# Convolution, matmul, rational function, matmul: whole-row loads, low parts of w_in on TensorE, shorter lags behind the first product

## The diff under test

Loads: the host lays x out as one row of 134 tokens per partition, the 6 ahead of it (zeros at a sequence's start) included, and w_in as [128, 2, 2048] with its lower 64 rows twice. So every window is one load of 128 rows, and w_in comes in four pieces of one load each. DVE's zeroing and the halo loads go. SyncE's order at the start is: taps 0, taps 1, window 0, w_in 0 and 1, window 1, w_in 2 and 3, then taps 2, taps 3, w_out.

Low parts of w_in: PE computes w_in - wi_hi into PSUM with an identity and a minus identity in fp32 (L723, L724 of the kernel after), and ScalarE copies it out as fp32r (L433). DVE does no part of it.

Convolution 1: DVE's share goes to POOL, which does all heads.

Lags: GATE_LAG 3 to 2, LAG 4 to 3, and ScalarE's step begins with logarithm and exponential of the group two before. The transposes of the first tile's successor are at q = 3 instead of 2 (FIRST_XT1).

```diff
-GATE_LAG = 3
-LAG = 4
+GATE_LAG = 2
+LAG = 3
-FIRST_XT1 = 2
+FIRST_XT1 = 3
...
-        DVE_HEADS = (22 * NH // 32, 12 * NH // 32)
+        DVE_HEADS = 22 * NH // 32
...
+            load_taps(0, 0)
+            load_taps(1, 1)
+            load_x(0, 0)
+            load_wi(0)
+            load_wi(1)
+            load_x(1, 1)
+            load_wi(2)
+            load_wi(3)
             sp.wait_ge(pre_sub, 1)
             load_taps(2, 0)
...
                 for n in range(CONV_STEPS):
-                    conv_step(s, n, s, s * CONV_STEPS, DVE_HEADS[s])
+                    conv_step(s, n, s, s * CONV_STEPS, DVE_HEADS if s == 0 else 0)
...
+            wi_hi_piece(0)
+            wi_hi_piece(1)
+            wi_lo_piece(0)
+            wi_hi_piece(2)
+            wi_lo_piece(1)
+            wi_hi_piece(3)
+            wi_lo_piece(2)
             hi_part1(0, 0, hps[:, BANK1, :])
             hi_part0(0, 0)
             act.wait_ge(pre_sub, 3)
             tap_exp(taps[0], pre_exp)
+            wi_lo_piece(3)
...
                 for q in range(GROUPS):
                     i = GROUPS * t + q
                     g = place(odd, q)
+                    if not first or q >= INVERT_LAG:
+                        def between():
+                            if taps_ahead and q == 3:
+                                act.wait_ge(sub_ready, t + 1)
+                                tap_exp(taps[1 - odd], exp_ready)
+
+                        invert(i - INVERT_LAG, t if q >= INVERT_LAG else t - 1, place(odd, q, INVERT_LAG), between)
...
                     if q == EVACUATE_AT and not first:
                         evacuate(t - 1, 1 - odd, stored_needed=not second)
-                    if not first or q >= INVERT_LAG:
-                        def between():
-                            if taps_ahead and q == 2:
-                                act.wait_ge(sub_ready, t + 1)
-                                tap_exp(taps[1 - odd], exp_ready)
-
-                        invert(i - INVERT_LAG, t if q >= INVERT_LAG else t - 1, place(odd, q, INVERT_LAG), between)
...
+            def wi_lo_piece(piece):
+
+                units = slice(piece * PIECE, (piece + 1) * PIECE)
+                pe.wait_ge(wi_hi_ready, piece + 1)
+                for n in range(2):
+                    pe.matmul(wi_lo_bank(piece, n), ident[:, :], wi_stage[:, n, units], start=True, stop=False)
+                    pe.matmul(wi_lo_bank(piece, n), minus_ident[:, :], wi_hi[:, n, units].bitcast(F32), start=False,
+                              stop=True).then_inc(wi_lo_in_psum, 1)
...
+            for piece in range(3):
+                wi_lo_piece(piece)
             pe.wait_ge(conv_steps, CONV_STEPS)
             pe.wait_ge(conv_by_dve, CONV_STEPS)
+            pe.wait_ge(wi_lo_ready, 2)
             transpose1(0, hps[:, BANK1, :])
             transpose0(0)
+            wi_lo_piece(3)
             tile(0, 0, first=True)
```

More of the change, by code:

```diff
@@ L239, in _, with load_wi @@
         def _(sp):
[L240 to L254, removed]
+            def load_wi(piece):
+                units = slice(piece * PIECE, (piece + 1) * PIECE)
+                sp.dma_start(wi_stage[:, :, units], w_in[:, :, units]).then_inc(wi_loaded[piece], 16)
@@ L268, in _ @@
[L268 to L274, removed]
             sp.wait_ge(pre_sub, 2)
             load_taps(3, 1)
+            sp.dma_start(wo[:, :, :], w_out.rearrange("(c p) d -> p c d", p=P)).then_inc(wo_loaded, 16)
@@ L535, in pre_softmax_end, with pre_conv @@
                                   ALU.mult).then_inc(pre_taps, 1)
-            def pre_conv(s):
-                count = DVE_HEADS[s]
-                cols = slice(0, count * HEAD_DIM)
-                done = s * CONV_STEPS
+            def pre_conv():
+                cols = slice(0, DVE_HEADS * HEAD_DIM)
                 def product(k):
-                    to = heads(dprod[k % 3]) if k else heads(conv[s])
-                    dve.tensor_tensor(to[:, 0:count, :], shifted(xwin[s], k)[:, 0:count, :],
-                                      tap(taps[s], k)[:, 0:count, :], ALU.mult).then_inc(conv_by_dve, 1)
-                dve.wait_ge(pre_taps, s + 1)
-                dve.wait_ge(x_loaded[s], after_dmas(s, s, HALO_DMAS))
+                    to = heads(dprod[k % 3]) if k else heads(conv[0])
+                    dve.tensor_tensor(to[:, 0:DVE_HEADS, :], shifted(xwin[0], k)[:, 0:DVE_HEADS, :],
+                                      tap(taps[0], k)[:, 0:DVE_HEADS, :], ALU.mult).then_inc(conv_by_dve, 1)
+                dve.wait_ge(pre_taps, 1)
+                dve.wait_ge(x_loaded[0], after_dmas(0, 0))
                 product(0)
@@ L677, in first_product @@
                     for m, (w, xt) in enumerate(terms):
-                        if very_first and n == 0 and m == 2:
+                        if first and q == 0 and n == 0 and m == 2:
                             pe.wait_ge(xt_lo_ready, 2)
@@ L717, in tile @@
                         transpose0(1 - odd)
-                    first_product(q, odd, first and q == 0)
+                    first_product(q, odd, first)
                     if first and q == LAG:
@@ L743, in _, with windows_of, stacked @@
                 back(TILES, TILES % 2, q)
-_INS = ["x", "weight_gen", "moe_w_in", "moe_w_out", "moe_a", "moe_b"]
+HALO_TOKENS = 6
+def windows_of(x):
+    B, S, D = x.shape
+    per_part = B * S // P
+    padded = np.zeros((B, S + HALO_TOKENS, D), x.dtype)
+    padded[:, HALO_TOKENS:] = x
+    rows = [padded[n, s:s + per_part + HALO_TOKENS] for n in range(B) for s in range(0, S, per_part)]
+    return np.stack(rows).reshape(P, (per_part + HALO_TOKENS) * D)
+def stacked(w_in):
+    return np.stack([w_in[0:P], np.concatenate([w_in[P:], w_in[P:]])], axis=1)
 def kernel(**inputs):
-    import numpy as np
     import concourse.bacc as bacc
```

113 lines of the change are left out of this document (52 added, 61 removed).

## The computation

```python
w = exp(weight_gen - max(weight_gen)); w = w / (sum(w) + 1e-9)     # 7 taps per token and head
y[b,s,h,:] = sum over k of w[b,s,h,k] * x_pad[b, s+k, h, :]         # causal, 6 zero tokens ahead of each sequence
h = y @ w_in                                                        # 192 -> 2048
g = (a0 + a1 h + a2 h^2 + a3 h^3) / (1 + |b0||h| + |b1| h^2 + 1e-6)
out = g @ w_out                                                     # 2048 -> 192
```

## Where the time went without the edit

| | us |
|---|---|
| median of 3 runs | 1386.74 (1386.43 to 1387.11) |
| the profiled execution | 1387.04 |
| its span, first to last instruction | 1385.2 |
| PE busy | 1308.2 (94%) |
| ScalarE (ACT) busy | 1256.8 (91%) |
| DVE busy | 1201.6 (87%) |
| POOL busy | 1035.9 (75%) |
| mean granted clock of TensorE | 0.991 of full speed |

### Its profile

How to read it: one execution, slowest core, us unless ns; L and a number is a source line. 1 busy time by engine, 2 the same in 40 slices (tenths; PEclk the granted TensorE clock), 3 DMA queues, 4 the chain that set the end, 5 groups by cost and what they waited for, 6 DMA issues and landing times.

```text
span 1385.2 us, 19121 instructions
## 1 busy us (share of the span) xinstructions
PE 1308.2 (94%) x6912; PEld 1176.5 (85%) x6912; DVE 1201.6 (87%) x841; ACT 1256.8 (91%) x1030; POOL 1035.9 (75%) x672
## 2 busy tenths in 40 slices
PE   0279999999999999999999999999999999999997
PEld 0268989989998988999888899999889899988987
DVE  2979898899899889989898998988999898898875
ACT  0379999999999999999999999999999999999995
POOL 0969887788788778878887888877788887787210
PEclk9989999999999999999999999999999999999998
DMA  2435455544544554554454455545445455533432
GB/s 90 126 92 135 97 120 125 125 91 111 127 103 114 131 120 89 120 119 111 111 134 111 92 125 111 120 111 134 99 95 134 105 119 118 130 80 80 102 73 65
DMA packets 35486, 152.21 MB, mean 110 GB/s; under 512 B 3992, under 2 KB 10260, under 8 KB 35472
## 3 DMA queue, kind: packets, MB, share of 16 engines
q0 software_dynamic: 18432, 100.67, 36.9%
q1 hardware_dynamic: 16752, 51.36, 11.1%
q10 hardware_dynamic: 288, 0.00, 0.0%
HBM read 38.78 MB, written 12.58 MB: 37 GB/s over the span
## 4 chain that ended last, share of the span: by engine, by line
PE 90%; DVE 3%; SPq 3%; ACT 2%; DMA 1%; issue 1%; DVEq 0%; ACTq 0%
PE ops L690 47%; PE hps L680 41%; SPq L245 1%; PE hps L658 1%; PE hps L665 1%; DMA num<-in_moe_w_in 1%; SPq L254 1%; DVE gate L607 1%; ACT den L474 1%; ACT num L482 1%; ACT beta L477 1%; DVE gate L545 0%; DVE num L623 0%; SPq L257 0%; ACT den L455 0%
## 5 line engine op out<-in xcount | busy, mean ns | idle before, releaser
L690 PE MATMUL ops<-wo,gate 128*128 128x192 f32 x4096 | 701.7, 327 | 4.4 <-DVE gate L607 3.5
L690 PEld LDWEIGHTS ops<-wo,gate 128*128 128x128 f32 x4096 | 675.6, 190 | 31.1 <-issue 12.5
L623 DVE TENSOR_TENSOR num<-num,hps 128x1536 f32<-128x1536 f32 (+1 forms) x192 | 301.5, 1570 | 129.1 <-ACT num L482 129.0
L331 POOL TENSOR_TENSOR conv<-conv,prod 128x768 f32<-128x768 f32 (+2 forms) x192 | 396.2, 2064 | 15.0
L607 DVE SCALAR_TENSOR_TENSOR gate<-num,coef,den 128x1536 f32<-128x1536 f32 (+1 forms) x192 | 402.4, 2096 | 2.3 <-issue 1.4
L327 POOL TENSOR_TENSOR prod<-xwin,taps 128x768 f32<-128x768 f32 (+2 forms) x192 | 334.2, 1740 | 3.4
L626 DVE SCALAR_TENSOR_TENSOR num<-num,coef,hps 128x1536 f32<-128x1536 f32 (+1 forms) x192 | 314.2, 1636 | 6.8
L482 ACT ACTIVATE num<-hps,coef 128x1536 f32<-128x1536 f32 (+1 forms) x192 | 287.0, 1495 | 0.0
L350 POOL DMA_DIRECT2D den<-beta x128 | 112.7, 881 | 228.2 <-ACT beta L477 220.2
L458 ACT ACTIVATE den<-den 128x1536 f32<-128x1536 f32 (+1 forms) x192 | 258.6, 1347 | 5.2
L455 ACT ACTIVATE den<-den 128x1536 f32<-128x1536 f32 (+1 forms) x192 | 259.6, 1352 | 0.0
(11 more groups left out here) (50 smaller groups left out, 725.9 us busy)
## 6 DMA issues: line engine op xcount, KB each, us to landing
den<-beta POOLq DMA_DIRECT2D x128, 768.0 KB, 5.8
xwin<-in_x SPq DMA_DIRECT2D x30, 960.0 KB
out<-out_sb SPq DMA_DIRECT2D x32, 384.0 KB, 5.2
taps_raw<-in_weight_gen SPq DMA_DIRECT2D x32, 112.0 KB, 4.8
wo<-in_moe_w_out SPq DMA_DIRECT2D x1, 1536.0 KB, 15.1
num<-in_moe_w_in SPq DMA_DIRECT2D x2, 512.0 KB, 6.5
num<-in_moe_w_in SPq DMA_DIRECT2D x4, 256.0 KB, 9.0
xwin<-in_x SPq DMA_DIRECT2D x1, 768.0 KB
```

The source lines that it names most:

```text
L331: pool.tensor_tensor(conv[parity][:, cols], conv[parity][:, cols], prod[k % 2][:, cols], ALU.add).then_inc(conv_steps, 1)
L623: dve.tensor_tensor(slot(num, g), slot(num, g), h_of(q), ALU.mult).then_inc(num2_ready, 1)
L690: last = pe.matmul(ops[:, j // 2, (j % 2) * D:(j % 2 + 1) * D], gate[:, g % GATE_RING, n * COLS + j * P:n * COLS + (j + 1) * P], wo[:, c, ...
```

## Measured

Run time went down by 1.8%.

The kernel after takes 1361.33 us (median of 4, 1359.48 to 1363.72), the kernel before 1386.59 beside it: a ratio of 0.9822 (95%: 0.981 to 0.9834), 25.3 us faster. Forecast: 1354.6, range 1350 to 1366. The profiled execution of after took 1363.72 with a span of 1361.9, the slowest of the four; the forecast's span was 1352.8, so this trace has 9.1 us to explain. The start gained less than reckoned, the end almost nothing, and the steady part, which "can only stay or get worse", got better.

What follows compares the result with a forecast made beforehand. It took TensorE's (PE's) work to bound the steady part, so gains come only at the ends: start 29.7 plus end 2.7 is 32.4 us, span 1385.2 to 1352.8, plus 1.84 around it 1354.6 us; range 1350 to 1366.

Steps and rivals of the forecast that it cites:

- can only stay or get worse: Steady part: the change adds no work to a tile, so no gain there; a tile stays at 40.6 us.
- part 1: Start: new loads, w_in low parts on PE, convolution 1 on POOL; start gain summed to 29.7 us.
- Landing near 7.3: Start: window 0 lands near 7.3 us, 1.21 MB at 306 GB/s from about 2.8; bounds 7 and 10.
- I take 23.5: Start: POOL's convolution 1 takes 23.5 us, ending at 45.0, 21.4 us earlier than before.
- Lands 5.8 later: Start: group 0's accumulate, issued at 45.0 us, lands 5.8 later, at 50.9.
- Gate 0 to 55.7, and PE's second product: Start: gate 0 is done at 55.7 us, then PE's second product of group 0 at half clock to 61.4.
- rival B: Steady part turns ScalarE-bound as logarithm 0 or 3 waits for its accumulate; break-even 1.05 us a tile; chance 0.09.
- the margin of 0.4 us: Steady part: accumulate lands at 7.9 us, logarithm 0 or 3 comes at 8.33; at worst -0.3.
- Since PE has no idle time to give back there: Steady part: reason why the new order's cost can't go below nothing; costed at nothing.
- F + 21.8: End: span ends 21.8 us after last first product's end F, against 27.1 before; 2.7 gained in all.
- up to 2.5 us: End: gain lost if the clock falls in the 2.4 us hole before second product 5.
- Rival A: Start gains less: late window, convolution 1 at 26 us, waits for convolution 2, half clock; 1363 us; chance 0.13.

Runs made afterwards that it cites:

- e5: Kernel after, with SyncE issuing each window load only once the accumulate of that tile's group 0 has landed: 1354.19 us.
- e4: Kernel after, with tile 0's ScalarE copy and DVE subtraction for tile 1's transposed second part ahead of logarithm 0 and gate 0: 1357.58 us.
- e1: Kernel after with its new start, but the lags, ScalarE order and first-transposes place of the kernel before: 1360.61 us.
- e3: Kernel before, with only ScalarE's copy of the output tile out of PSUM moved ahead of group 3's linear part: 1378.16 us.
- r_after: Kernel after run once more, unchanged, as reference on the same chip: 1359.24 us.
- e2: Kernel before, with only the new lags, ScalarE order and place of the first transposes: 1377.83 us.
- f1: Kernel after's start with the lags and ScalarE order of before, plus the output tile's copy moved earlier: 1351.02 us.
- e6: Kernel after with both the earlier copy and subtraction for tile 1's second part and the later window loads: 1352.91 us.
- e7: Kernel after with GATE_LAG 3 and LAG 4 again, ScalarE's step still beginning with the logarithm: 1362.43 us.
- f3: Kernel after with earlier copy and subtraction, later window loads, and three unused fp32 products in PE's last hole: 1351.92 us.

## Looking back

### Why the prediction came out as it did

The median lies inside the range, and "faster" was right. Point by point, in the profiled execution, against the forecast's span of 1352.8:

**The start, +10.5 us.** Tile 1's first group done at 90.6 and not 80.1. Four steps of part 1 are off:
- "Landing near 7.3": 9.34, since the DMA engines moved almost nothing before 5.5 us; 306 GB/s from 2.8 on was wrong twice, the start and the rate. The sum itself gives 2.8 + 4.0 = 6.8; the forecast does not say where the other 0.5 comes from. POOL began 1.9 late. The bounds, 7 and 10, held it.
- "I take 23.5" for convolution 1: 23.48 to 46.16, 22.7 with the gaps. The term that I called the one everything hangs on was 0.8 too long; the issue of the accumulate came 1.2 late in all.
- "Lands 5.8 later": 9.79, +4.0. I had the landing from the steady part of before, where the window load is issued 2.7 us ahead of the accumulate (514.23 and 516.91) and lands before it. At the start SyncE issues the load of window 3 at 46.25, 0.09 behind the accumulate at 46.16, both freed by the same last step of convolution 1. e5 shows the cost.
- "Gate 0 to 55.7, and PE's second product": the product also needs bank 0 of ops, in which the transposed x of tile 1 lies until DVE has subtracted it. With the lag of three that wait stands ahead of second product 0; I had it ahead of group 4, where it costs nothing. And ScalarE makes the copy for this only behind the logarithm that waits for the accumulate, and behind group 2. Gate 0 was ready at 60.9, PE began at 67.76. e4 shows it. Of the 12.1 us at the product's start, 12.9 at its end (it took 6.50, not 5.7), 2.4 were taken up by waits that I had counted behind it and that no longer came.

So the new head of ScalarE's step, which the forecast costed for the steady part alone, decided at the start: 5.2 us of late landing went straight into group 2, xt and gate 0. In e1 the same late landing, 11.0, cost 0.3.

**Tiles 1 to 3, +3.6.** From T2 to tile 5 it takes 124.7 us, where three tiles are 121.0. Three accumulates of group 0 or 3 land late: 9.17 us at 94.80, 0.3 behind a window load; 7.65 at 137.07, 2.0 behind one; and 7.97 at 158.44, with no window load within 19 us (what held that one up is open). PE waits three times, for 0.42 us at 183.93 and as the timeline of after shows:

```profile
112.22 4.14 PE L681 MATMUL ops<-wo,gate 128*128 128x192 f32 x24 [1.30 <-ACT out_sb L453]
...
122.32 0.51 PE L671 MATMUL hps<-xt_hi,wi_hi 128*128 128x512 f32 x1 [0.59 <-DVE num L615]
```

In the first of these the copy stands behind a logarithm that waited for its accumulate of 94.80 until 103.99. This is rival B's mechanism, transient: it was described right, with its place and its price, and I gave it to the steady part, where it is nearly absent. From 200 to 1300 us the list of waits of after has

```profile
ACT den L485 <- PE hps L671: 22.8, 29, 0.9
...
ACT den L459 <- DMA den<-beta: 0.6, 2, 0.4
```

0.6 us of waits for the accumulate: the margin of 0.4 us worked out from the earlier trace rows held, and ScalarE's wait for PE shrank from the 38.2 of the earlier trace rows.

The Trainium skill (DMA: Bandwidth & Descriptors, section on queues, rings and completion order) has a semaphore write land only after every earlier write of that engine, across queues. I had set this aside because the steady landings do not show it. That was a weak reason: a load of 4.7 us issued 2.7 ahead of the accumulate has landed before it anyway, so those rows can't tell. Where the two are issued together the accumulate lands 3.4 to 5.2 us late (9.2 in after to 11.0 in e1). That agrees with the rule and as well with plain sharing of the engines (share 0.95 to 1.07 in the windows above); no run here separates them.

**The steady part, -7.9.** 31 tiles of 40.347 and not 40.603 us; the copy's 0.24 is 7.5 of it. "Since PE has no idle time to give back there" failed. The busy share counts modelled ends of matmuls, and a wait that ends just as PE wants its first weights shows as a longer product, 4.14 for 3.90, and as a wait on PEld. (ScalarE, which rival B calls 97% busy, was at 272.29 of 283, 96%.) The sign was there in the trace of before, and the earlier trace rows show only products of 3.90. Since the loss sat in the copy's place on ScalarE, e3 gets it back with one moved line.

**The end, +3.3.** Reckoned F + 21.8, measured F + 25.1. Chain of the end of after, and ScalarE's last logarithm in its timeline:

```profile
1340.49 5.78 DMA den<-beta
1346.27 4.28 issue
1350.55 1.83 DVE gate L596
1352.38 0.04 issue
1352.42 5.86 PE ops L681 x24
```

```profile
1347.46 1.49 ACT L459 ACTIVATE den<-den 128x1536 f32<-128x1536 f32 x1 [3.99 <-DMA den<-beta]
```

The chain reckons the landing at 5.78. The profile of the accumulate itself has 6.9 us from issue to landing here, 6.2 in r_after and 5.8 in e2, and the logarithm starts at once behind it. Why the last landing varies so stays open: no window load is near it. The last product takes 5.86 at a granted clock of 0.63 and then 0.51:

```profile
1352.00:1354.00 2.00, 1.58 (x5) 1.58 (x6) 0.36 (x1) 0.00 (x0) 0.00 (x0) 0.63 0.00 0
1354.00:1356.00 2.00, 2.00 (x8) 2.00 (x8) 0.00 (x0) 0.00 (x0) 0.00 (x0) 0.51 0.00 0
```

That is the half level, 1.2 GHz, behind a hole of 3.2 us. The forecast named this case and put up to 2.5 us on it, but took the other. In r_after, the same kernel, it ran at full clock:

```profile
1349.46 4.18 PE ops L681 x24
```

The hole ahead of it was 2.48 there. Its length doesn't decide alone: one of 2.07 in e2 was followed by half clock (5.84), and of two holes of 2.52 ahead of the last 64 records one, in e3, was followed by 12.35 us and one, in f1, by 10.67. So part of the scatter between executions of one kernel (4.2 us in after) is this.

The four add to +9.5 (10.5 + 3.6 - 7.9 + 3.3) against 9.1; 0.4 I can't place. Two errors of opposite sign, 7.9 in the steady part and some 7 where the order meets the start, nearly cancelled, which is luck and not skill. Rival A's time of 1363 was near, but of its four causes only the window (1.9 of its 2.5) and the clock behind a hole (0.8 on second product 0) were at work; the two large ones, the accumulate's landing and the bank, it does not name. Its third, PE waiting for POOL's convolution 2, was just missed in after (POOL done at 94.31, PE there at 94.46) and came in e4, e6, e7 and f3, for 2.6 to 2.8 us: the next limit of the start.

Of the signs named ahead, these came: the accumulate between 43 and 49 (46.16), hardly a wait for DMA from 200 to 1300, and one hole before the last 24 records, though of 3.23 us and not 2 to 3. These did not: POOL's first step at 7.6 (9.47), PE's last hole before 85 (the one of 1.30 ahead of 112.22), a tile of 40.6 (40.35).

### What to carry to other kernels

A margin worked out in the steady part says nothing of the first tiles: there the same events (a buffer freed, its load, its accumulate) come at once. List for the start every wait that an instruction carries, banks included, whenever a lag changes. A DMA wait moved to the head of an engine's step makes everything behind it as late as the DMA; keep independent work ahead of it where the landing is least sure. And when an engine is busy for 100%, look for groups of the same instruction that take longer at one place of the loop, and at the waits of the weight loads: a copy that is just in time can be late.

### What the hardware showed that was not expected

- The accumulate (786 KB, SBUF to SBUF) lands in 5.8 us alone, and 9.2 to 11.0 us after its issue when a 983 KB load is issued within 0.3 us of it.
- A kernel's first loads moved 26 GB/s from 4 to 5 us, 173 from 5 to 6 and then 399; the first window landed 7.68 us after its issue, where steady ones take 4.7.
- A semaphore that arrives as PE wants its weights cost 0.24 us of a product of 12 matmuls, 24 records (4.14 for 3.90) with 0.02 us of idle time of PE in the records.
- A hole of 2.5 us before PE's last work left the granted clock at 1.00 in one execution and at half in another, at a price of 1.7 us for 24 or for 64 records.
